# Nine tiles of the last block without a split of g, and four last Newton steps shared by ScalarE and GpSimd

**Profiler page.** The page is one execution under the profiler, slowest core; times in us unless marked ns, Lnnn a source line. Parts: engine busy times, 40 slices in busy tenths (PEclk is TensorE's granted clock), DMA queues, the critical chain, the costliest instruction groups (busy, mean ns, idle before and its releaser), DMA issues.

```text
span 1203.0 us, 18353 instructions
## 1 busy us (share of the span) xinstructions
PE 1180.6 (98%) x5154; PEld 965.6 (80%) x5154; DVE 1160.3 (96%) x1780; ACT 1171.3 (97%) x2240; POOL 1079.1 (90%) x834
## 2 busy tenths in 40 slices
PE   8999999999999999999999999999999999999977
PEld 6778888888888888888888888888888888888754
DVE  7899999999999999999999999999999999999898
ACT  8899999999999999999999999999999999999998
POOL 6889989999999989999899998999989999998876
PEclk9999999999999999999999999999999999999999
DMA  5400000000001000010000000000000000000000
GB/s 149 150 1 10 9 15 1 23 10 23 1 1 32 1 23 1 1 32 1 23 1 23 9 1 23 1 24 10 1 23 1 23 1 14 1 1 14 1 14 13
DMA packets 10021, 21.17 MB, mean 18 GB/s; under 512 B 1600, under 2 KB 1856, under 8 KB 9920
## 3 DMA queue, kind: packets, MB, share of 16 engines
q1 hardware_dynamic: 9632, 20.00, 5.7%
q10 hardware_dynamic: 288, 0.01, 0.0%
HBM read 13.72 MB, written 6.29 MB: 17 GB/s over the span
## 4 chain that ended last, share of the span: by engine, by line
PE 85%; ACT 6%; DVE 5%; issue 3%; DMA 0%; POOL 0%; ACTq 0%; SPq 0%; DVEq 0%; POOLq 0%
PE h L326 43%; PE y0b_acc L343 4%; PE y0a_acc L338 4%; PE y0b_acc L344 4%; PE y0a_acc L340 4%; PE y0a_acc L339 4%; PE y1a_acc L338 4%; PE y1b_acc L344 4%; PE y1a_acc L339 4%; PE y1b_acc L343 4%; PE y1a_acc L340 4%; ACT g_hi L541 1%; DVE g L512 1%; DVE num L467 1%; ACT num L449 1%
## 5 line engine op out<-in xcount | busy, mean ns | idle before, releaser
L478 POOL TENSOR_TENSOR den<-den,sqr 128x512 f32<-128x512 f32 x246 | 359.2, 1460 | 90.6 <-ACT den L455 86.2
L535 POOL TENSOR_TENSOR g_lo<-g,g_hi 128x512 fp32r<-128x512 f32 x255 | 333.9, 1309 | 2.8 <-ACT g_hi L541 2.8
L442 POOL TENSOR_TENSOR g_lo<-r,g_hi 128x512 fp32r<-128x512 f32 x235 | 307.3, 1307 | 5.5 <-ACT g_hi L541 3.6
L472 DVE SCALAR_TENSOR_TENSOR num<-num,coef,h 128x512 f32<-128x512 f32 x246 | 183.8, 747 | 8.2
L505 DVE SCALAR_TENSOR_TENSOR h<-num,coef,h 128x512 f32<-128x512 f32 x238 | 178.0, 748 | 0.2
L467 DVE TENSOR_TENSOR num<-num,h 128x512 f32<-128x512 f32 x246 | 167.8, 682 | 10.5 <-ACT num L449 4.1
L449 ACT ACTIVATE num<-h,coef 128x512 f32<-128x512 f32 x246 | 176.3, 717 | 0.2
L541 ACT ACTIVATE g_hi<-g 128x512 fp32r<-128x512 f32 x255 | 167.9, 659 | 1.9 <-DVE g L512 0.4
L482 ACT ACTIVATE rsq<-den 128x512 f32<-128x512 f32 x246 | 158.7, 645 | 10.7 <-POOL den L478 7.9
L428 DVE SCALAR_TENSOR_TENSOR r<-r,h 128x512 f32<-128x512 f32 x235 | 160.7, 684 | 4.7 <-ACT r L421 3.6
L498 DVE SCALAR_TENSOR_TENSOR den<-den,h 128x512 f32<-128x512 f32 x238 | 161.7, 679 | 0.6 <-ACT h L494 0.3
(11 more groups left out here) (153 smaller groups left out, 2991.0 us busy)
## 6 DMA issues: line engine op xcount, KB each, us to landing
stage_w<-w_pack SPq DMA_DIRECT2D x16, 448.0 KB, 3.4
raw_a<-x_a SPq DMA_DIRECT2D x16, 259.0 KB, 3.3
out<-y_a SPq DMA_DIRECT2D x16, 256.0 KB, 2.0
out<-y_b SPq DMA_DIRECT2D x16, 128.0 KB, 2.3
raw_b<-x_b SPq DMA_DIRECT2D x14, 129.5 KB, 2.7
raw_b<-x_b SPq DMA_DIRECT2D x4, 65.5 KB, 4.9
tap_ab<-taps ACTq DMA_DIRECT2D x1, 7.0 KB, 3.0
coef<-coefs ACTq DMA_DIRECT2D x1, 3.0 KB, 2.7
```

The costliest lines, as they stand in the source:

```text
L442: eng.tensor_tensor(g1_lo[t % 2][:, :], gated(t)[:, :], f32(g1_hi[t % 2][:, :]), ALU.subtract).then_inc(S["g1lo"], 1)
L472: eng.scalar_tensor_tensor(out=n, in0=n, scalar=a1, in1=h2_of(t), op0=ALU.add, op1=ALU.mult).then_inc(S["num1"], 1)
L478: eng.tensor_tensor(den_of(t), den_of(t), sqr_of(t), ALU.add).then_inc(S["den_sum"], 1)
L535: eng.tensor_tensor(g2_lo[t % 2][:, :], g2[t % 2][:, :], f32(g2_hi[t % 2][:, :]), ALU.subtract).then_inc(S["g2lo"], 1)
```

**Timings so far.**

- median of 3 runs: 1204.71 us (1204.55 to 1205.15)
- profiled execution, its own time: 1204.87 us
- span in the profile: 1203.0 us
- TensorE matmul busy: 1180.6 us (98%)
- VectorE busy: 1160.3 us (96%)
- ScalarE busy: 1171.3 us (97%)
- GpSimd busy: 1079.1 us (90%)

**Reference program.**

```python
def _moe2_ref(x, w_in, w_out, a, b):
    h = x @ w_in                      # 8192 x 192 @ 192 x 2048
    h2 = h * h
    h3 = h2 * h
    P = a[0] + a[1] * h + a[2] * h2 + a[3] * h3
    Q = 1.0 + np.abs(b[0]) * np.abs(h) + np.abs(b[1]) * h2
    g = P / (Q + 1e-06)
    return (g @ w_out).astype(np.float32)
```

**Patch.** Of the last 16 tiles the nine with index 255 - i for i in FULL are no longer split: their out-product is two float32 matmuls with the raw weights, which are loaded once more by nine DMAs into buffers that are no longer used. For the four in LAST_STEP_GPSIMD the last Newton step is done as a ScalarE pass that subtracts 2 from `den`, followed by a multiplication on GpSimd. The plans TURN and END are reordered, and one extra tile of layer 2 moves from step 233 to step 235.

```diff
-EXTRA = (233,)
+EXTRA = (235,)
...
-    "tensor": [("in2", 1), ("out2", 5)],
-    "scalar": [("rsq2", 1), ("x2b_hi", SUM1, 1), ("abs2", 0), ("sq2", 0), ("y1a_out", SUM1, -2), ("rec2", 1),
-             ("y2a_out", SUM2, -1), ("g2hi", 2), ("lin2", 0), ("y2b_move", SUM2, -2), ("x2a_hi", SUM1, -2)],
-    "vector": [("num2", 1), ("g2lo", 3), ("x2b_res", SUM1, 3), ("x2b_lo", SUM1, 5), ("y2b_sum", SUM2, -1),
-             ("g_neg", 2), ("num1", 1), ("newton", 1), ("g_first", 1)],
-    "gpsimd": [("g2lo", 3), ("den_sum", 0), ("x2a_lo", SUM1, 1)],
+    "scalar": [("y2a_out", SUM2, -1), ("sq2", 0), ("rsq2", 1), ("y1a_out", SUM1, -3), ("abs2", 0),
+             ("x2b_hi", SUM1, -2), ("rec2", 1), ("less_two", 2), ("lin2", 0), ("g2hi", 2), ("x2a_hi", SUM1, -3),
+             ("y2b_move", SUM2, -3)],
+    "vector": [("num2", 1), ("g_neg", 2), ("num1", 1), ("x2b_lo", SUM1, 8), ("newton", 1), ("g_first", 1),
+             ("x2b_res", SUM1, 3), ("g2lo", 2), ("y2b_sum", SUM2, -2)],
+    "gpsimd": [("den_sum", 0), ("g2lo", 2), ("x2a_lo", SUM1, 4), ("g_neg", 2)],
...
-    "tensor": [("out2", 4), ("in2", -2)],
+    "tensor": [("out2", 6), ("in2", 1)],
...
+FULL = (2, 3, 5, 6, 8, 9, 11, 12, 14)
+LAST_STEP_GPSIMD = (3, 6, 9, 12)
...
+        full = sorted(NT - 1 - i for i in FULL)
+        on_gpsimd = [NT - 1 - i for i in LAST_STEP_GPSIMD]
+        spent = [r1[0], r1[1], y_a[0], raw_a[1], x2b_rest]
+        w_full = {t: spent[i // 2][:, i % 2 * (DA + DB):(i % 2 + 1) * (DA + DB)] for i, t in enumerate(full)}
...
         def raw_quotient(t):
-            return quotient(t) if t < NT - 1 else num_of(t)
+            return num_of(t) if t in on_gpsimd or t == NT - 1 else quotient(t)
...
+            if t in full:
+                eng.wait_ge(d_w_full, 16 * len(full))
+                wait_g(eng, t)
+                w, g = w_full[t], g2[t % 2][:, :]
+                eng.matmul(ya_acc[1][:, :], w[:, 0:DA], g, start=False, stop=False)
+                eng.matmul(yb_acc[1][0:DB, :], w[:, DA:DA + DB], g, start=False, stop=False) \
+                    .then_inc(S["n2_done"], 1)
+                spare_products(eng, t)
+                return
...
+        def less_two(eng, t):
+            if t in on_gpsimd:
+                eng.wait_ge(S["newton"], t + 1)
+                eng.activation(den_of(t), den_of(t), ACT.Copy, bias=-2.0).then_inc(S["less_two"], 1)
+
         def g_neg(eng, t):
+            if (t in on_gpsimd) != (eng is nc.gpsimd):
+                return
             eng.wait_ge(S["newton"], t + 1)
             eng.wait_ge(S["g_first"], t + 1)
-            after(eng, S["g2lo"], t - 1)
-            eng.scalar_tensor_tensor(out=g2[t % 2][:, :], in0=den_of(t), scalar=2.0,
-                                     in1=raw_quotient(t), op0=ALU.subtract, op1=ALU.mult) \
-               .then_inc(S["g_done"], 1)
+            if t - 2 in full:
+                eng.wait_ge(S["n2_done"], t - 1)
+            else:
+                after(eng, S["g2lo"], splits(t - 2))
+            if eng is nc.gpsimd:
+                eng.wait_ge(S["less_two"], gpsimds(t))
+                eng.tensor_tensor(g2[t % 2][:, :], den_of(t), raw_quotient(t), ALU.mult) \
+                    .then_inc(S["g_gpsimd"], 1)
+            else:
+                eng.scalar_tensor_tensor(out=g2[t % 2][:, :], in0=den_of(t), scalar=2.0,
+                                         in1=raw_quotient(t), op0=ALU.subtract, op1=ALU.mult) \
+                   .then_inc(S["g_done"], 1)
...
         def g2hi(eng, t):
+            if t in full:
+                return
...
+        def load_w_full(eng):
+            for name, count in (("g1lo", NT), ("x2a_lo", NB), ("conv_a_tap", K * NB), ("x2b_lo", NB)):
+                eng.wait_ge(S[name], count)
+            for t in full:
+                f = t % NF
+                at = in_cols + f % WCHUNK * (DA + DB)
+                eng.dma_start(w_full[t], w_pack[1, f // WCHUNK, :, at:at + DA + DB]).then_inc(d_w_full, 16)
```

More of the change, by code:

```diff
@@ L97 @@
     "sync": [("store_y", SUM2, 1)],
-    "tensor": [("out2", 4), ("in2", -2)],
[L99 to L103, removed]
+    "tensor": [("out2", 6), ("in2", 1)],
+    "scalar": [("less_two", 2), ("y1a_out", SUM1, 0), ("rsq2", 1), ("x2a_hi", SUM1, 0), ("abs2", 0),
+             ("x2b_hi", SUM1, -10), ("sq2", 0), ("rec2", 1), ("y2a_out", SUM2, 2), ("lin2", 0), ("g2hi", 2),
+             ("y2b_move", SUM2, 3)],
+    "vector": [("num2", 1), ("y2b_sum", SUM2, 0), ("num1", 1), ("g_neg", 2), ("x2b_res", SUM1, -3), ("g2lo", 6),
+             ("x2b_lo", SUM1, -2), ("newton", 1), ("g_first", 1)],
+    "gpsimd": [("g_neg", 3), ("x2a_lo", SUM1, -2), ("den_sum", 0), ("g2lo", 2)],
 }
@@ L253, in quotient, with fulls, splits, gpsimds @@
             return ([ya_acc[0], yb_acc[0]][t % 2] if t >= SPARE else h_banks[bank2[t]])[:, :]
+        full = sorted(NT - 1 - i for i in FULL)
+        on_gpsimd = [NT - 1 - i for i in LAST_STEP_GPSIMD]
+        spent = [r1[0], r1[1], y_a[0], raw_a[1], x2b_rest]
+        w_full = {t: spent[i // 2][:, i % 2 * (DA + DB):(i % 2 + 1) * (DA + DB)] for i, t in enumerate(full)}
+        def fulls(t):
+            return sum(u <= t for u in full)
+        def splits(t):
+            return t + 1 - fulls(t)
+        def gpsimds(t):
+            return sum(u <= t for u in on_gpsimd)
+        def wait_g(eng, t):
+            if t in on_gpsimd:
+                eng.wait_ge(S["g_gpsimd"], gpsimds(t))
+            elif t >= 0:
+                eng.wait_ge(S["g_done"], t + 1 - gpsimds(t))
         def raw_quotient(t):
-            return quotient(t) if t < NT - 1 else num_of(t)
+            return num_of(t) if t in on_gpsimd or t == NT - 1 else quotient(t)
         def den_of(t):
@@ L274, in wait_buffer @@
                     eng.wait_ge(S[name], count)
+            elif used == "g_done":
+                wait_g(eng, t - 4)
             else:
                 eng.wait_ge(S[used], t - 3)
+                if used == "g_first" and t - 4 in on_gpsimd:
+                    wait_g(eng, t - 4)
         d_raw = [sem(f"d_raw{i}") for i in range(2)]
@@ L281, in build_program @@
         d_w = [sem(f"d_w{i}") for i in range(W_STAGES)]
+        d_w_full = sem("d_w_full")
         d_const, d_tap, d_out_a, d_out_b = (sem(n) for n in ("d_const", "d_tap", "d_out_a", "d_out_b"))
         names = """h1_done relu1 gate1 g1hi g1lo n1_done
-                   h2_done lin2 abs2 sq2 num2 num1 den_sum rsq_done rec newton g_first g_done
+                   h2_done lin2 abs2 sq2 num2 num1 den_sum rsq_done rec newton g_first g_done less_two g_gpsimd
                    g2hi g2lo n2_done n2a_done
@@ L387, in pe_out2 @@
                 eng.wait_ge(S["g1lo"], EARLY)
+            if t in full:
[7 more added lines that the diff above has]
+                return
             if t < NT - 2:
-                eng.wait_ge(S["g2lo"], t + 1)
+                eng.wait_ge(S["g2lo"], splits(t))
                 out_product(eng, 1, t, g2_hi[t % 2], g2_lo[t % 2], ("y2a_out", "y2b_sum")) \
@@ L401, in pe_out2 @@
             yb = yb_last if last else yb_acc[1][:, :]
-            eng.wait_ge(S["g2hi"], t + 1)
+            eng.wait_ge(S["g2hi"], splits(t))
             eng.matmul(ya_acc[1][:, :], a_hi, g_hi[:, :], start=False, stop=False)
@@ L492, in rec2 @@
             else:
-                eng.wait_ge(S["g_done"], t - 1)
+                wait_g(eng, t - 2)
             eng.activation(quotient(t), rsq[t % 2][:, :], ACT.Square).then_inc(S["rec"], 1)
@@ L506, in g_first @@
                                      op0=ALU.add, op1=ALU.mult).then_inc(S["g_first"], 1)
+        def less_two(eng, t):
+            if t in on_gpsimd:
+                eng.wait_ge(S["newton"], t + 1)
+                eng.activation(den_of(t), den_of(t), ACT.Copy, bias=-2.0).then_inc(S["less_two"], 1)
         def g_neg(eng, t):
+            if (t in on_gpsimd) != (eng is nc.gpsimd):
+                return
             eng.wait_ge(S["newton"], t + 1)
             eng.wait_ge(S["g_first"], t + 1)
-            after(eng, S["g2lo"], t - 1)
-            eng.scalar_tensor_tensor(out=g2[t % 2][:, :], in0=den_of(t), scalar=2.0,
-                                     in1=raw_quotient(t), op0=ALU.subtract, op1=ALU.mult) \
-               .then_inc(S["g_done"], 1)
+            if t - 2 in full:
[10 more added lines that the diff above has]
+                   .then_inc(S["g_done"], 1)
         def g2hi(eng, t):
+            if t in full:
+                return
             after(eng, S["n2_done"], t - 1)
             if t < NT - 1:
-                eng.wait_ge(S["g_done"], t + 1)
+                wait_g(eng, t)
                 ins = round_hi(eng, g2_hi[t % 2][:, :], g2[t % 2][:, :])
@@ L528, in g2lo @@
         def g2lo(eng, t):
-            if (t == NT - 1) != (eng is nc.vector):
+            if t in full or (t == NT - 1) != (eng is nc.vector):
                 return
-            eng.wait_ge(S["g2hi"], t + 1)
+            eng.wait_ge(S["g2hi"], splits(t))
             if t == NT - 1:
```

(9 more changed lines are left out.)

**Outcome.** The kernel needs nearly the same time, 0.18% less.

The changed kernel takes 1202.57 us (median of 22 runs, 1202.35 to 1202.71) against 1204.68 us (22 runs, 1204.53 to 1205.15): 2.11 us less, a ratio of 0.9982 with the interval 0.9976 to 0.9989 (1.3 to 2.9 us less). The profiled execution took 1202.42 us, its span is 1200.3 us (before 1204.87 and 1203.0).

What follows compares the result with a forecast made beforehand. ScalarE and VectorE were both taken to bind the last block; ScalarE loses 2.6 us and VectorE 2.5 us, so the end comes about 2.5 us earlier. Expected was 1202.4 us, range 1200.6 to 1204.8 us.

Steps and rivals of the forecast that it cites:

- Term of VectorE: Last block: four last Newton steps move from VectorE to GpSimd, taking 4 x 0.62 = 2.5 us off VectorE.
- Term of ScalarE: Last block: nine roundings go (4.7 us), four passes come (2.1 us), so ScalarE loses 2.6 us; three tiles take 8.8 us.
- The moved tile and the reordered passage: Ahead of the last block: the reordered turn may cost or give a few tenths; the moved tile had no price.
- TensorE's price: Last block: five products become two in float32; the pair fits under about 1.8 us, gain gone at about 2.1 us.
- The strong way to the other side: Last block: float32 pair of 2.6 us or more, TensorE pacing three tiles at about 10.4 us, end near 1208 us.
- The end of the chain: Kernel's end: may save a few tenths of a us, as tile 253 no longer passes GpSimd's subtraction.
- GpSimd, right: Last block: GpSimd gets 9 x 1.3 us less and 4 x 1.3 us more work, and does not bind.

**Why the prediction was right, and where its sum was not.**

The forecast was 1202.4 us, and the kernel takes 1202.57 us. The sum behind it, 2.5 us off 1204.7 us, gives 1202.2 us; the 0.2 us between the two has no term. The largest chance, 0.48, went to a gain of more than 0.2%, and the measured 0.18% lies within 0.2%, which had 0.37.

The main cause of the gain is the one forecast: in the last block ScalarE and VectorE both set the pace, and the change takes work off both. Before it three tiles took 9.33 us; with the nine undivided tiles and the four shared steps they take 8.85 us, which is 1.94 us over the four rounds by the starts of VectorE's raw quotients. With the new plans alone, no tile undivided and no step shared, the kernel took 1204.50 us where the kernel before took 1205.15 us; with the nine tiles undivided but VectorE keeping its steps 1204.40 us; with only the four shared tiles undivided 1204.76 us. Neither relief pays alone: at the last tile these kernels are 0.62 to 0.65 us ahead of the kernel before, the changed kernel 2.56 us. That the total came out within 0.2 us is in part luck, as three terms that were wrong or missing cancel, told below.

**Term of VectorE, mis-sized.** For the four last Newton steps taken off VectorE the sum had 4 x 0.62 = 2.5 us, with 0.62 us the mean distance of VectorE's operations. VectorE gained 1.94 us. The changed kernel's timeline shows why. It has the two numerator steps `num2` (L509) and `num1` (L514), of which the second reads the result of the first, once without and once with a last Newton step (L569) between them.

```profile
1167.37 0.68 DVE L509 TENSOR_TENSOR conv_b<-conv_b,h 128x512 f32<-128x512 f32 x1
...
1168.08 0.75 DVE L514 SCALAR_TENSOR_TENSOR conv_b<-conv_b,coef,h 128x512 f32<-128x512 f32 x1
...
1178.86 0.68 DVE L509 TENSOR_TENSOR conv_b<-conv_b,h 128x512 f32<-128x512 f32 x1
1179.45 0.68 DVE L569 SCALAR_TENSOR_TENSOR g<-stage_w,y0a_acc 128x512 f32<-128x512 f32 x1
1180.05 0.74 DVE L514 SCALAR_TENSOR_TENSOR conv_b<-conv_b,coef,h 128x512 f32<-128x512 f32 x1
```

With the step in between, `num1` starts 1.19 us after `num2`; without it, 0.71 us. The removed operation frees 0.48 us, and four times 0.48 us is 1.9 us. Of the 0.14 us missing from each 0.62 us, 0.12 us is that `num1` starts 0.71 us after `num2` when it follows directly, where the Newton step, which does not read `num2`'s result, starts 0.59 us after it.

**Term of ScalarE, right for a round.** Seventeen operations for three tiles at 0.52 us were to take 8.8 us, and the roundings are 8.81 us apart. VectorE's 8.85 us is a little more. Neither engine shows a wait between 1158 and 1186 us, so over four rounds each runs at its own pace. The chain of work that ended last passes over ScalarE up to 1184.2 us, then over GpSimd and, from 1188.5 us on, over TensorE; VectorE is not on it there. So the 1.94 us is VectorE's gain, and the end of the kernel follows it only nearly.

**The moved tile and the reordered passage, not in the sum.** The extra tile of layer 2 that goes from step 233 to 235 was given no price. With it put back alone the kernel took 1203.42 us, 1.73 us below the kernel before instead of 2.11, and VectorE stood level with the kernel before at tile 237 where all kernels with the moved tile are 0.38 to 0.46 us ahead. Why the tile is worth less time there was not looked into. The reordered passage into the last block gives another 0.15 to 0.18 us by the tiles up to 243; the prediction had left its sign open. By chance these 0.6 us stand in for what VectorE's term lacked and for what was lost at the end: 0.62 + 1.94 - 0.14 = 2.42 us by the span, beside the 2.5 us of the sum.

**TensorE's price, above the stated bound, and harmless.** The prediction said that a float32 pair has to fit in 1.8 us. It takes 1.95 us, and the gain stayed. The bound was too tight, because 2.57 us was taken as TensorE's own work for a divided tile. Without waits its ten products take twice 1.14 us, 2.28 us; the first reading held the slow start after a wait (0.50 us for the first product, 1.26 us for five) and the tail of the last product. In its place comes a cost that the prediction did not have: the five products behind a float32 pair take 1.27 us. An estimate from these numbers and the 8.85 us of a round puts the bound at (8.85 - 2.28 - 2 x 1.27) / 2 = 2.0 us. The strong way to the other side, a pair of 2.6 us, did not come (its terms, four rounds of 10.4 us for 9.33 us, would end near 1209 us, not 1208). It was not far off, though: a whole round of TensorE's own work takes 8.70 us, 0.15 us under the pace, and one more float32r product in each round cost 0.24 us at the end.

**The end of the chain.** A few tenths of gain were thought possible there, as tile 253 no longer passes GpSimd's subtraction; 0.14 to 0.16 us were lost. The changed kernel's timeline shows TensorE working without a break from the float32 pairs to the last products, so that the freed subtraction brings nothing:

```profile
1190.53 0.97 PE L415 MATMUL h<-win_hi,wout 128*128 128x512 f32 x3
1191.34 1.02 PE L425 MATMUL y1a_acc<-g,x2b_rest 128*128 128x512 f32 x2
1192.29 1.07 PE L426 MATMUL y1b_acc<-g,x2b_rest 128*64 128x512 f32 x2
1193.29 0.73 PE L415 MATMUL h<-win_hi,wout 128*128 128x512 f32 x2
1193.86 0.40 PE L445 MATMUL y1a_acc<-g_hi,wout 128*128 128x512 f32 x1
...
1194.10 0.63 ACT L584 ACTIVATE g_hi<-conv_b 128x512 fp32r<-128x512 f32 x1 [1.28 <-DVE conv_b L547]
...
1195.02 0.39 PE L445 MATMUL y1a_acc<-g_hi,wout 128*128 128x512 f32 x1
...
1196.16 0.62 PE L452 MATMUL h<-g_lo,wout 128*64 128x512 f32 x2
```

The high part of the last tile is ready at 1194.73 us (1194.10 + 0.63), and TensorE takes it up 0.29 us later, at 1195.02. In the kernel before it came 0.08 us later (1197.57 and 1197.65):

```profile
1196.94 0.63 ACT L525 ACTIVATE g_hi<-conv_b 128x512 fp32r<-128x512 f32 x1 [1.28 <-DVE conv_b L505]
...
1197.65 0.47 PE L403 MATMUL y1a_acc<-g_hi,wout 128*128 128x512 f32 x1
```

Five of the products on that unbroken stretch are not work for the output. The products of L415 (`spare_products`) write a bank that nothing reads; the kernel before has the same ones, there beside waits of 0.96 and 0.99 us for GpSimd. In the changed kernel they take 0.81 us (1190.53 to 1191.34) and 0.57 us (1193.29 to 1193.86) of the chain that ended last. No run leaves them out, so how much of the loss is theirs is open; by the 0.29 us above, an estimate of what could come back is at most 0.3 us, if the granted clock stays.

**GpSimd, right.** It is busy for 7.1 of 10 us (before 8.1) and does not bind in the rounds; TensorE waits 0.3 us for its multiplication at tiles 243 and 252. The multiplication takes 1.30 us, and VectorE's operations beside it keep 0.68 and 0.75 us. The Trainium skill, page "GPSIMD Engine Reference", section "Specifications", says that GpSimd shares its SBUF interfaces with VectorE and meets contention with VectorE instructions in a 2-port performance mode or with two SBUF inputs. VectorE's operations in those rows read one operand from PSUM (the bank of h or the quotient), and the durations agree with that rule; the contention itself is not in these rows.

What stays uncertain is the split of the medians: changed kernel less plans alone is 1.5 us by the medians, which come from two measurements beside kernels before of 1204.7 and 1205.15 us, and 1.85 us by the ends of the spans (2.42 less 0.57).

**What to carry to other kernels.**

Where two engines are both full, take from both in the same step and size the gain by the one that frees less; relief of one alone bought nothing here, and two half-changes are what shows it. Price a removed operation by the distance of its neighbours with and without it, not by the engine's mean distance: between two dependent operations part of it was cover. And before work goes to the engine that "follows", measure its own work from a stretch in which it does not wait, and look at what fills it at the end: products put in while it used to wait can end up on the chain.

**What the runs showed of the hardware.**

- A float32 out-product pair (128 x 128 and 128 x 64 weights, 512 columns) takes 1.95 us at the full granted clock, beside 1.14 us for the five float32r products that it replaces, so one float32 product costs 0.98 us where a float32r product costs 0.23 us, 4.3 times as much. The half-width weights of the second save nothing: 0.95 and 1.00 us from start to start (1174.18, 1175.13, 1176.13). The change back costs too: five float32r products behind a float32 pair take 1.27 us, the first of them 0.34 us from start to start.
- On VectorE an operation that reads the result of the one just before it started 0.71 us after it (1167.37 and 1168.08), and one that did not read that result 0.59 us after it (1178.86 and 1179.45).
- ScalarE's recorded durations do not add up to its pace: where it was full a rounding shows 0.71 us, and 0.63 us behind a wait in the kernel in which VectorE kept all its steps, while the mean distance of starts was 0.52 us (8.81 us for seventeen). With only the four shared tiles undivided the durations grew from round to round (an absolute value of 0.71 us at 1168.62, of 0.78 us at 1177.87), the starts were 9.25 us apart and the ends 9.32 us; VectorE's pace was the 9.32 us of the ends.
